# Attention scores in float32, the halves of the keys on halves of the partitions, in place of a split of q and k

### What does this kernel compute?

```
scores = scale * matmul(q, k.T)               # 4 batches, 8 heads, 576 positions, 64 wide
scores = where(scores >= max(scores) - tau, scores, -1e9)
attn = softmax(scores)
x = reshape(attn @ v)                         # 2304 tokens x 512
h = x @ w_in;  g = h * tanh(softplus(h));  x = g @ w_out      # 512 -> 2048 -> 512
out = ((x @ w_a) * (x @ w_b)) @ w_out2                        # 512 -> 1536 -> 512
```

### Which lines change?

q and k stay in float32 and are no longer split. k is multiplied with the scale once a pair, by GpSimd (by VectorE for the first pair). The first 288 keys of each head lie on partitions 0 to 63 and the other 288 on partitions 64 to 127; q lies on both halves, loaded twice. A score tile is two float32 matmuls of 64 contraction rows, each on its own half of the partitions and into its own PSUM bank; the tile of the last queries is four of 64 contraction rows and 64 queries, by head and half of the keys. That tile now has head 0 on output partitions 0 to 63 and head 1 on 64 to 127, and the evacuation of its transposes is three activations instead of two.

```diff
-            q_t, k_hi, k_lo = [None, None], [None, None], [None, None]
+            q_raw, k_raw = [None, None], [None, None]
             for i in (1, 0):
-                q_t[i] = sb1(f"q_t{i}", [P, QW], f32r)
-                k_hi[i] = sb1(f"k_hi{i}", [P, 2, SEQ], f32r)
-                k_lo[i] = sb1(f"k_lo{i}", [P, 2, SEQ], f32r)
-            qk_raw = [sb1(f"qk_raw{i}", [P, 2, 2, SEQ]) for i in (1, 0)][::-1]
+                q_raw[i] = sb1(f"q_raw{i}", [P, 2, SEQ])
+                k_raw[i] = sb1(f"k_raw{i}", [P, 2, HALF])
...
+        HALVES = [slice(0, HD), slice(HD, P)]
...
-                for half in range(2):
-                    rows = slice(half * HD, (half + 1) * HD)
-                    raw = qk_raw[p % 2]
-                    sp.dma_start(raw[rows, 0, :, :], qkT[p, :, 0, :, :]).then_inc(s_qk[p % 2], 16)
-                    sp.dma_start(raw[rows, 1, 0, LEFT:], qkT[p, :, 1, 0, 0:SEQ - LEFT]).then_inc(s_qk[p % 2], 16)
-                    sp.dma_start(raw[rows, 1, 0, 0:LEFT], qkT[p, :, 1, 0, SEQ - LEFT:]).then_inc(s_qk[p % 2], 16)
-                    sp.dma_start(raw[rows, 1, 1, :], qkT[p, :, 1, 1, :]).then_inc(s_qk[p % 2], 16)
+                for half, rows in enumerate(HALVES):
+                    sp.dma_start(k_raw[p % 2][rows, :, :],
+                                 qkT[p, :, :, 1, half * HALF:(half + 1) * HALF]).then_inc(s_qk[p % 2], 16)
+                    sp.dma_start(q_raw[p % 2][rows, :, :], qkT[p, :, :, 0, :]).then_inc(s_qk[p % 2], 16)
...
-                if p == 2:
-                    sp.wait_ge(s_loA, 2)
-                sp.wait_ge(s_lo, 4 * (p - 2) + 2)
+                sp.wait_ge(s_S, TILES * (p - 1))
...
-                    pe.wait_ge(s_zero, 4)
-                    pe.wait_ge(s_loA, 2)
+                    pe.wait_ge(s_zero, 2)
+                    pe.wait_ge(s_scale0, 1)
+                elif n == 4:
+                    pe.wait_ge(s_scale0, 2)
                 elif t == 0:
-                    pe.wait_ge(s_lo, 4 * p)
-                elif t == 4:
-                    pe.wait_ge(s_lo, 4 * p + 2)
+                    pe.wait_ge(s_scale, p)
                 if n > START:
                     pe.wait_ge(s_mask, n - 1)
                 elif n > 2:
                     pe.wait_ge(s_mask, n - 2)
-                q, khi, klo = q_t[p % 2], k_hi[p % 2], k_lo[p % 2]
+                q, k = q_raw[p % 2], k_raw[p % 2]
                 if t == 4:
-                    for half in range(2):
-                        o = scores_in(n)[:, half, :]
+                    for half, rows in enumerate(HALVES):
                         for h in range(2):
-                            z = q[:, 4 * P:5 * P] if h == 0 else q[:, 5 * P:6 * P]
-                            for a, b, k0 in tail_of(h, half):
-                                pe.matmul(o[:, a:b], z, khi[:, h, k0:k0 + b - a], start=h == 0, stop=False)
-                                last = pe.matmul(o[:, a:b], z, klo[:, h, k0:k0 + b - a], start=False, stop=h == 1 and b == HALF)
+                            last = pe.matmul(scores_in(n)[h * HD:(h + 1) * HD, half, 0:HALF], q[rows, h, 4 * P:SEQ],
+                                             k[rows, h, :], start=True, stop=True)
                 else:
                     h, b = t // 5, t - 5 * (t // 5)
-                    q0 = P * b + h * (BQ + LEFT)
-                    for half in range(2):
-                        o, cols = scores_in(n)[:, half, 0:HALF], slice(half * HALF, (half + 1) * HALF)
-                        pe.matmul(o, q[:, q0:q0 + P], khi[:, h, cols], start=True, stop=False)
-                        last = pe.matmul(o, q[:, q0:q0 + P], klo[:, h, cols], start=False, stop=True)
+                    for half, rows in enumerate(HALVES):
+                        last = pe.matmul(scores_in(n)[:, half, 0:HALF], q[rows, h, b * P:(b + 1) * P],
+                                         k[rows, h, :], start=True, stop=True)
                 last.then_inc(s_S, 1)
...
-                elif q == 0:
-                    act.wait_ge(s_lo, 4 * PAIRS - 2)
-                elif q == 2:
+                elif q == 5:
                     act.wait_ge(s_S, TILES * (PAIRS - 1))
-                elif q == 5:
+                elif q == 7:
...
-            def split_hi(p, w, h):
-
-                if p >= PAIRS:
-                    return
-                if w == 0 and h == 0:
-                    if p > 1:
-                        act.wait_ge(s_S, TILES * (p - 1))
-                    act.wait_ge(s_qk[p % 2], 128 * ((p + 1) // 2))
-                if w == 0:
-                    act.activation(q_t[p % 2][:, h * BQ:h * BQ + SEQ], qk_raw[p % 2][:, h, 0, :], ACT.Copy,
-                                   scale=SCALE).then_inc(s_hi, 1)
-                else:
-                    act.activation(k_hi[p % 2][:, h, :], qk_raw[p % 2][:, h, 1, :], ACT.Copy).then_inc(s_hi, 1)
...
                 if i == 4:
-                    for h in range(2):
-                        done = act.activation(to[:, 5 * h:5 * h + 4, 4 * P:SEQ],
-                                              PT[u % 2][:].rearrange("p (j c) -> p j c", c=P)[:, :, h * HD:(h + 1) * HD], ACT.Copy)
+                    low, high = HALVES
+                    by_block = PT[u % 2][:].rearrange("p (j c) -> p j c", c=P)
+                    act.activation(to[:, 0:4, 4 * P:SEQ], by_block[:, :, 0:HD], ACT.Copy)
+                    act.activation(to[high, 4:8, 4 * P:SEQ], by_block[low, :, HD:P], ACT.Copy)
+                    done = act.activation(to[low, 5:9, 4 * P:SEQ], by_block[high, :, HD:P], ACT.Copy)
                 elif i == 5:
                     for h in range(2):
-                        done = act.activation(to[h * HD:(h + 1) * HD, 4, 4 * P:SEQ],
+                        done = act.activation(to[h * HD:(h + 1) * HD, 4 + 4 * h, 4 * P:SEQ],
...
-                split_hi(m + 1, 0, 0)
-                split_hi(m + 1, 1, 0)
...
-            for half in range(2):
-                rows = slice(half * HD, (half + 1) * HD)
-                act.dma_start(qk_raw[0][rows, 1, 0, LEFT:], qkT[0, :, 1, 0, 0:SEQ - LEFT]).then_inc(s_qk0[1], 16)
-                act.dma_start(qk_raw[0][rows, 1, 0, 0:LEFT], qkT[0, :, 1, 0, SEQ - LEFT:]).then_inc(s_qk0[1], 16)
-                act.dma_start(qk_raw[0][rows, 1, 1, :], qkT[0, :, 1, 1, :]).then_inc(s_qk0[1], 16)
-            act.wait_ge(s_qk0[0], 32)
-            act.activation(q_t[0][:, 0:SEQ], qk_raw[0][:, 0, 0, :], ACT.Copy, scale=SCALE).then_inc(s_hiA, 1)
-            act.activation(k_hi[0][:, 0, :], qk_raw[0][:, 0, 1, :], ACT.Copy).then_inc(s_hiA, 1)
-            act.wait_ge(s_qk0[1], 96)
-            act.activation(q_t[0][:, BQ:BQ + SEQ], qk_raw[0][:, 1, 0, :], ACT.Copy, scale=SCALE).then_inc(s_hi, 1)
-            act.activation(k_hi[0][:, 1, :], qk_raw[0][:, 1, 1, :], ACT.Copy).then_inc(s_hi, 1)
+            for half, rows in enumerate(HALVES):
+                act.dma_start(k_raw[0][rows, 1, :], qkT[0, :, 1, 1, half * HALF:(half + 1) * HALF]).then_inc(s_qk0[1], 16)
+                act.dma_start(q_raw[0][rows, 1, :], qkT[0, :, 1, 0, :]).then_inc(s_qk0[1], 16)
...
-            dve.wait_ge(s_hiA, 1)
-            low = slice(HD, P)
-            dve.scalar_tensor_tensor(out=q_t[0][low, 0:SEQ], in0=qk_raw[0][low, 0, 0, :], scalar=SCALE,
-                                     in1=q_t[0][low, 0:SEQ].bitcast(f32),
-                                     op0=ALU.mult, op1=ALU.subtract).then_inc(s_loA, 1)
-            dve.wait_ge(s_hiA, 2)
-            dve.tensor_tensor(k_lo[0][:, 0, :], qk_raw[0][:, 0, 1, :], k_hi[0][:, 0, :].bitcast(f32),
-                              ALU.subtract).then_inc(s_loA, 1)
+            for h in range(2):
+                dve.wait_ge(s_qk0[h], 64)
+                k = k_raw[0][:, h, :]
+                dve.tensor_scalar(k, k, SCALE, None, ALU.mult).then_inc(s_scale0, 1)
...
+            def scale(p):
                 if p >= PAIRS:
                     return
-                n = 4 * p - 2 + 2 * h
-                q, q_hi = qk_raw[p % 2][:, h, 0, :], q_t[p % 2][low, h * BQ:h * BQ + SEQ]
-                pool.wait_ge(s_hi, n + 2)
-                pool.tensor_tensor(k_lo[p % 2][:, h, :], qk_raw[p % 2][:, h, 1, :], k_hi[p % 2][:, h, :].bitcast(f32),
-                                   ALU.subtract).then_inc(s_lo, 1)
-                pool.tensor_scalar(q, q, SCALE, 1.0, ALU.mult, ALU.mult).then_inc(s_scale, 1)
-                pool.wait_ge(s_lo, n + 1)
-                pool.wait_ge(s_scale, n // 2 + 1)
-                pool.tensor_tensor(q_hi, qk_raw[p % 2][low, h, 0, :], q_hi.bitcast(f32), ALU.subtract).then_inc(s_lo, 1)
-                pool.wait_ge(s_lo, n + 2)
+                k = k_raw[p % 2][:].rearrange("p h s -> p (h s)")
+                pool.wait_ge(s_qk[p % 2], 64 * ((p + 1) // 2))
+                pool.tensor_scalar(k, k, SCALE, 1.0, ALU.mult, ALU.mult).then_inc(s_scale, 1)
...
-            split_lo(0, 1)
             for m in range(PAIRS):
                 normalise(m - 1, 1)
```

(47 more changed lines are left out.)

### Where does the old version spend its time?

How to read it: one execution, slowest core, us unless ns; L and a number is a source line. 1 busy time by engine, 2 the same in 40 slices (tenths; PEclk the granted TensorE clock), 3 DMA queues, 4 the chain that set the end, 5 groups by cost and what they waited for, 6 DMA issues and landing times.

```text
span 1173.5 us, 18509 instructions
## 1 busy us (share of the span) xinstructions
PE 1134.1 (97%) x6648; PEld 1030.8 (88%) x6648; DVE 699.4 (60%) x1471; ACT 559.0 (48%) x1083; POOL 298.3 (25%) x346
## 2 busy tenths in 40 slices
PE   5899999999899999999999999999999999999998
PEld 4676777776599999999999999999999999999997
DVE  6888888888599878878787895331121121211211
ACT  4788888888655545444454555332121221211211
POOL 5888888987200000000000014630000000000000
PEclk7899999999999999999999999999999999999999
DMA  6343333322421000000000012410000000000000
GB/s 156 70 104 76 81 104 78 79 64 85 141 76 47 1 1 1 0 0 0 0 0 0 10 31 70 126 54 27 1 27 0 0 27 0 15 12 0 28 1 27
DMA packets 32044, 47.45 MB, mean 40 GB/s; under 512 B 5872, under 2 KB 15088, under 8 KB 31984
## 3 DMA queue, kind: packets, MB, share of 16 engines
q1 hardware_dynamic: 31504, 46.09, 14.7%
q10 hardware_dynamic: 480, 0.59, 0.2%
HBM read 41.94 MB, written 4.72 MB: 40 GB/s over the span
## 4 chain that ended last, share of the span: by engine, by line
PE 82%; POOL 6%; DVE 6%; issue 3%; ACT 2%; DMA 1%; ACTq 0%; POOLq 0%; DVEq 0%
PE YB L343 6%; PE YB L345 6%; PE YB L344 6%; PE HB L343 6%; PE HB L344 6%; PE HB L345 6%; PE AB L343 4%; PE OB L411 4%; PE BB L345 4%; PE OB L410 4%; PE AB L344 4%; PE AB L345 4%; PE BB L344 4%; PE BB L343 4%; PE OB L409 4%; DVE nmax L736 3%
## 5 line engine op out<-in xcount | busy, mean ns | idle before, releaser
L899 DVE TENSOR_TENSOR bc<-AB,bc 128x384 f32<-128x384 f32 x72 | 40.1, 557 | 262.1 <-ACT bc L702 262.1
L928 POOL TENSOR_TENSOR W<-stage,W 128x512 fp32r<-128x512 f32 x39 | 53.0, 1381 | 432.7 <-ACT W L491 432.6
L702 ACT ACTIVATE bc<-BB 128x384 f32<-128x384 f32 x72 | 35.3, 490 | 262.6 <-PE BB L345 259.6
L343 PE MATMUL YB<-g_hi,W 128*128 128x384 f32 x384 | 129.9, 338 | 4.2 <-DVE g_lo L816 4.2
L345 PE MATMUL YB<-g_hi,W 128*128 128x384 f32 x384 | 129.7, 338 | 0.0
L343 PE MATMUL HB<-x_hi,W 128*128 128x384 f32 x384 | 129.6, 337 | 0.0
L344 PE MATMUL YB<-g_lo,W 128*128 128x384 f32 x384 | 129.6, 337 | 0.0
L344 PE MATMUL HB<-x_lo,W 128*128 128x384 f32 x384 | 129.3, 337 | 0.0
L345 PE MATMUL HB<-x_hi,W 128*128 128x384 f32 x384 | 129.1, 336 | 0.0
L736 DVE TENSOR_REDUCE nmax<-S 128x1 f32<-128x576 f32 x139 | 104.6, 753 | 26.8 <-PE S L239 14.7
L503 ACT ACTIVATE e_sb<-S,nmax 128x576 f32<-128x576 f32 x139 | 101.4, 742 | 14.4 <-DVE nmax L736 11.3
(11 more groups left out here) (94 smaller groups left out, 2660.0 us busy)
## 6 DMA issues: line engine op xcount, KB each, us to landing
stage<-w SPq DMA_DIRECT2D x68, 256.0 KB, 2.7
qk_raw<-qkT SPq DMA_DIRECT2D x32, 288.0 KB, 3.9
v_sb<-v SPq DMA_DIRECT2D x16, 320.0 KB, 2.9
out<-xT SPq DMA_DIRECT2D x18, 256.0 KB, 2.6
qk_raw<-qkT SPq DMA_DIRECT2D x30, 144.0 KB, 3.4
qk_raw<-qkT SPq DMA_DIRECT2D x30, 128.0 KB, 3.8
qk_raw<-qkT SPq DMA_DIRECT2D x30, 16.0 KB, 3.4
qk_raw<-qkT ACTq DMA_DIRECT2D x2, 144.0 KB, 5.4
```

What stands on the lines that cost most here:

```text
L343: pe.matmul(o, w_hi, m_hi, start=first, stop=False)
L928: pool.tensor_tensor(w_slot(at, 1), stage[stage_of[q]][:], w_slot(at, 0).bitcast(f32), ALU.subtract).then_inc(s_wlo, 1)
```

### What were the times without the change?

| what | before |
|---|---|
| time, median of 3 | 1174.91 us (1174.9 to 1176.6) |
| profiled execution, its own time | 1175.79 us |
| its span | 1173.5 us |
| busy PE, DVE, ACT, POOL | 1134.1, 699.4, 559.0, 298.3 us |

### Faster or slower?

New time over old: 1.006, so slower.

The kernel takes 1183.17 us after the change (median of 4, 1182.5 to 1183.66) beside 1175.76 us before it on the same chip: 7.4 us more, ratio 1.006, 95% interval 1.0047 to 1.0072. The change made the kernel 0.6% slower.

A forecast was written before the change was run, and what follows sets the result against it. All four engines were taken as close to binding in the attention, PE busiest at 96.1%. Gains of 0.7 and 0.3 against 0.65 us gave 0.35 a pair, 5.6 over 16; with the start about 11 us: 1164 us, range 1148 to 1186.

The forecast's parts named there:

- the price of the new tile: Full score tiles on TensorE: four records take 0.70 us against 0.62, 0.08 more, for eight tiles 0.65 us a pair.
- what the splits cost: Attention: removing both splits gains 0.7 us a pair from VectorE's wait for the tail, some 0.3 from freed ScalarE and GpSimd.
- The tail: The tail's score tile on TensorE: eight records, 1.19 us, stays about as it was.
- The third activation: Evacuation on ScalarE: it loses four activations a pair and gains one, within some 0.3 us a pair from freed engines.
- The start: First pair of heads: it loses its split chain, estimated at 4 us.
- The strongest way to the slower side: Score matmuls: row halves don't overlap, a tile takes 0.97 us, the tail 1.94, time about 1217 us; slower had 0.23.
- the first weights: First feed-forward weights: they get GpSimd sooner, a gain of 1 to 2 us.

### Why was the prediction wrong?

The forecast was 11 us faster, 1164 us with 1148 to 1186, and slower had a chance of 0.23. The time, 1183.17 us, lies inside the range, near its end; the direction was wrong. That it lies inside is luck: a gain of 8.3 us on the tail's tile was not forecast, and without it the time would be about 1191.5 us.

**The main cause.** TensorE sets the pace of the attention (busy 96.8 of 100 us after the change), and the float32 matmuls of 64 rows take more of it on full tiles, nearly all of it before they begin. With the splits taken away and nothing else, the kernel took 1171.5 us; with the full tiles' new form added it took 1188.77 us. Against the kernel before on the same chip the first is 4.1 us less and the second 12.4 us more, so that form costs 16.4 us. It falls on the eight full tiles of a pair of heads, 128 in all (the ninth, the tail, holds the last 64 queries of both heads). Two pairs took 34.63 us without splits and 37.03 us with that form, and the starts of the matmuls in the two traces, added up over such rounds of sixteen full tiles, show where the 2.40 us lie:

- From the last transpose to the score matmul it was 2.39 us and is 4.32 us, 1.93 more. Ten of the sixteen tiles begin 0.20 us after the start of the last transpose instead of 0.03. Five begin only after 0.30 to 0.47 us with either form, mostly because they wait for VectorE to free a buffer, and hide the late entry; one, behind the tail's single transpose, begins after 0.26 instead of 0.11 us.
- The transposes themselves take 0.37 us more, as the second of a group starts 0.17 us after the first instead of 0.11 when the group follows a new tile.
- The tiles, from their first record to the next operation, were 11.04 us and are 11.14 us, 0.10 more. In front of transposes a tile takes 0.69 us instead of 0.60 to 0.65, in front of values 0.69 us instead of 0.69 to 0.71. One a round, whose values wait for ScalarE's evacuation, takes 0.85 us instead of 1.09, which hides 0.24 us of the difference.

**A step that failed: the price of the new tile.** The prediction took it from value products in the trace before, as 0.70 us for four records (a float32 matmul leaves two in the trace) against 0.62, which made 0.65 us more a pair, 10.4 us in all. The 0.70 was right to 0.01, but it counted from the tile's own first record to the next operation and took the way in as unchanged. Measured were 1.20 us a pair: 0.97 on the way in, 0.18 in the transposes and 0.05 in the tile itself. The trace before had only entries by matmuls of 128 rows, so it couldn't show this price directly; it did show that a change of the tile's shape has a price, as the same score tile took 0.69 to 0.71 us in front of the values, which use halves of the columns, and 0.60 to 0.65 us in front of transposes. Full tiles as float32r matmuls of 64 rows began 0.20 us after the last transpose, as in the changed kernel; float32 matmuls of 128 rows 0.11 us after it, and float32r matmuls of 128 rows 0.03. So 64 rows alone bring the late entry, and float32 a part of it on its own; the two don't add. In the trace the weight load of the 64-row matmul starts after 0.17 us of idle, while that of the 128-row float32r matmul follows the transposes' loads at once. That the load waits until the transposes have left the array fits this, but it is a reading and was not isolated. The Trainium skill, page "TensorE: Matmul & The Clock Gate", section "Part 3: Packing small matmuls — row/col tiling", says that weight loads overlap with running matmuls only where the row group differs; in the same section it also lets a load into the background weight buffer run ahead. The trace agrees with the first for the 64-row loads, which share rows with the transposes and start late; the 128-row float32r loads, which share all rows and start at once, go against it, while the second would allow them.

**The step that failed by most: what the splits cost.** The prediction read VectorE's 5.7 us of waiting for the tail's scores, in eight pairs, as the late split and put the gain at 0.7 us a pair, with 0.3 for the freed engines, 16 us in all. With no split in the later pairs the wait was 5.6 us and the gain 0.2 us a pair (0.41 in two), 4.1 us in all, 12 us short. The wait was the tail tile's own length on TensorE, ten matmuls in 1.2 to 1.3 us: with the tail's new form alone it fell to 1.4 us.

**The tail was sized wrong the other way.** It was to stay at 1.19 us by the eight records of the values. It takes 0.64 to 0.65, with its four products on four quarters of the array and not on two halves. With the tail alone changed the kernel took 1164.0 us, 12.4 less than before, 8.3 of it beyond the gain of the missing splits.

**The third activation was booked as nothing but a part of a gain.** ScalarE lost four activations and gained one, yet the new one stands where TensorE waits for the tail's evacuation: with two activations again the kernel took 1179.34 us, 3.6 us closer to the kernel before (3.8 over it instead of 7.4).

**The start was sized too high.** The first pair's split chain was estimated at 4 us. The row maximum of the tenth tile, the first after that pair, starts at 23.64 us instead of 24.91, 1.3 us earlier.

**What held.** The strongest way to the slower side, that row halves don't overlap, did not occur: with all 128 rows a tile took 1.06 us and the kernel 1211.04 us. From the last row maximum to the first feed-forward matmul it is 1.2 us less, where 1 to 2 were estimated for the first weights; that the weights are the reason was not isolated. In sum, against the kernel before: 4.07 us off for the splits, 16.43 on for the full tiles, 8.34 off for the tail and 3.64 on for the third activation make 7.66 us more, where 7.41 was measured. What had no run of its own, as the first pair's splits, the loads and the product with the scale, adds up to little.

### What carries over to other kernels?

Price a matmul between its neighbours, from the start of the group ahead of it to the start of the one behind it: here a change of the rows it uses cost 0.97 us a pair on the way in and 0.05 in the tiles themselves. A wait named after a producer is not yet the fault of what feeds that producer; take the feeder away in thought, and see whether the producer's own length explains the wait. A change with several parts is best judged one part at a time: here the tail's form alone was worth 8.3 us and was buried under the rest.

### What did the runs show of the hardware that was not expected?

- After transposes of 128 rows, a score matmul starts 0.03 us after the start of the last transpose if it is float32r with 128 rows, 0.11 us if it is float32 with 128 rows, and 0.20 us if it has 64 rows, in float32 and in float32r alike.
- A score tile of four float32r matmuls of 128 rows takes 0.60 to 0.65 us up to transposes of the same shape and 0.69 to 0.71 us up to value products on halves of the columns.
- Two float32 products of 288 columns take 0.69 us on two row halves and about 1.06 us with all rows; four products on quarters of the array take 0.64 us.
